# Six instead of ten attention units ahead of the first theta tile

## The diff under test

The list `order` is written anew up to the end of batch 1's mixer. Six units stand ahead of the first theta tile, and the end of the last two units stands between batch 0's theta tiles. Units 6 to 9 move behind the start of batch 0's mixer; one of the nine units that batch 0's loop then takes is left of batch 2 and goes on in the next loop. The item `tile` is divided: PE and DVE keep `tile`, and ACT's part becomes `xtail`, `x_hi` and `sines`, which have places of their own. Loads for the units behind `EARLY` are issued after the token weights'. Token weights 5 to 8 stand in one row behind `front` 1. The last six matmuls to keep PE warm are gone, and the two units whose values DVE copies are 4 and 5 instead of 6 to 9.

```diff
@@ -164,7 +164,7 @@
 
         psum = keep.enter_context(nc.psum_tensor("psum", [P, 8, 512], f32))
         SCORES, EARLY_SCORES, TURNED, VALUES = 0, 5, 2, 4
-        EARLY = 10
+        EARLY = GB
         FRONT = 2
         RING, WHOLE_RING = (5, 6, 7), (5, 6, 7, 0, 1, 2, 3, 4)
         SPARE = RING[-1]
@@ -213,7 +213,7 @@
             upto = min(upto, reached[follows[what]] if what in follows else NU)
             for k in range(reached[what], upto):
                 made.append((what, k))
-                if what in ("score", "value") and k + SLOTS < NU:
+                if what in ("score", "value") and k + SLOTS < NU and not EARLY <= k + SLOTS < EARLY + SLOTS:
                     made.append(("load_qk" if what == "score" else "load_v", k + SLOTS))
             reached[what] = max(reached[what], upto)
             return made
@@ -236,42 +236,53 @@
                     made.append(("load_w", j + ahead))
             return made
 
+        def tiled(b, s):
+            late = s + XS < NS
+            return ([("xtail", b)] if s == 0 else []) + ([("x_hi", b, s + XS)] if late else []) + [("tile", b, s), ("sines", b, s)] + ([("x_lo", b, s + XS)] if late else [])
+
+        def x(b, s):
+            return [("x_hi", b, s), ("x_lo", b, s)]
+
         order = [("load_qk", 0), ("load_qk", 1), ("load_qk", 2), ("load_v", 0), ("load_mask",), ("load_v", 1)]
-        order += step(0) + step(1) + [("load_v", 2), ("keep_warm", 7)] + step(2) + [("load_w", 0), ("load_w", 1), ("keep_warm", 4)]
-        order += step(3) + [("load_w", 2)] + step(4) + [("load_w", 3), ("load_w", 4)] + weigh("theta", 0, ahead=0)
-        order += step(5) + [("load_w", 5)] + weigh("theta", 1, ahead=0) + step(6) + [("load_w", 6)] + weigh("theta", 2, ahead=0)
-        order += step(7) + [("load_w", 7)] + weigh("theta", 3, ahead=0) + step(8) + [("load_w", 8)] + weigh("tok", 0, ahead=0)
-        order += step(9) + [("load_w", 9), ("x", 0, 0)] + drain(10) + [("load_w", 10)] + weigh("tok", 1, ahead=0)
-        order += [("load_w", 11), ("x", 0, 1), ("x", 0, 2)] + weigh("tok", 2, 3)
-        order += [("table",), ("keep_warm", 6), ("tile", 0, 0)] + weigh("tok", 4)
-        order += [("tile", 0, 1), ("rotate", 0, 0), ("split", 0, 0)] + weigh("tok", 5)
-        order += [("tile", 0, 2)] + drain(11) + [("rotate", 0, 1), ("split", 0, 1)] + weigh("tok", 6)
-        order += [("tile", 0, 3), ("rotate", 0, 2), ("split", 0, 2), ("front", 0)] + weigh("tok", 7)
-        order += [("tile", 0, 4), ("rotate", 0, 3), ("split", 0, 3), ("front", 1)] + weigh("tok", 8)
-        order += drain(12) + [("rotate", 0, 4), ("split", 0, 4)]
-        order += [("front", 2)] + drain(13) + [("front", 3)] + [("front", 4)]
+        order += step(0) + step(1) + [("load_v", 2), ("load_w", 0), ("keep_warm", 7)] + step(2) + [("load_w", 1), ("load_w", 2), ("keep_warm", 4)]
+        order += step(3) + [("load_w", 3)] + weigh("theta", 0, ahead=0) + step(4) + [("load_w", 4)] + weigh("theta", 1, ahead=0)
+        order += step(5) + [("load_w", 5)] + weigh("theta", 2, 3, ahead=0) + drain(6) + [("load_w", 6), ("load_w", 7)]
+        order += flow("turn", 5) + flow("value", 4) + x(0, 0) + [("table",), ("load_w", 8)] + weigh("tok", 0, ahead=0)
+        order += flow("value", 5) + x(0, 1) + [("x_hi", 0, 2), ("load_w", 9), ("tile", 0, 0)] + flow("turn", 6) + [("sines", 0, 0), ("x_lo", 0, 2)]
+        order += [("tile", 0, 1)] + flow("value", 6) + x(0, 3) + [("xtail", 0), ("rotate", 0, 0), ("sines", 0, 1), ("split", 0, 0)]
+        order += weigh("tok", 1, ahead=0) + [("load_w", 10), ("tile", 0, 2), ("rotate", 0, 1), ("x_hi", 0, 4), ("sines", 0, 2), ("split", 0, 1)]
+        order += weigh("tok", 2, ahead=0) + [("load_w", 11), ("tile", 0, 3), ("x_lo", 0, 4), ("rotate", 0, 2), ("sines", 0, 3), ("split", 0, 2)]
+        order += weigh("tok", 3, ahead=0) + [("load_w", 12), ("front", 0)] + weigh("tok", 4, ahead=0)
+        order += [("tile", 0, 4), ("rotate", 0, 3), ("sines", 0, 4), ("split", 0, 3), ("front", 1)]
+        order += [("load_qk", EARLY), ("load_v", EARLY), ("load_qk", EARLY + 1)] + weigh("tok", 5, 6, 7, 8, ahead=0)
+        order += [("rotate", 0, 4), ("split", 0, 4), ("front", 2), ("front", 3), ("front", 4)]
+        order += [("load_v", EARLY + 1), ("load_qk", EARLY + 2), ("load_v", EARLY + 2)]
+        order += [("load_w", j) for j in range(KD + NZ, KD + NZ + STAGES)]
         order += [("mix", 0, j) for j in range(FRONT)]
         at = EARLY
         for b in range(B - 1):
             n = b + 1
-            xs_of = [("x", n, s) for s in range(XS)]
+            xs_of = [item for s in range(XS) for item in x(n, s)]
             if b == 0:
-                order += step(at) + [("mix", b, 2)] + step(at + 1) + [("mix", b, 3)] + step(at + 2) + step(at + 3) + [("mix", b, 4)] + step(at + 4)
-                order += step(at + 5) + xs_of + [("mix", b, 5), ("tile", n, 0), ("tile", n, 1), ("rotate", n, 0), ("mix", b, 6)]
-                order += [("tile", n, 2), ("rotate", n, 1), ("tile", n, 3), ("rotate", n, 2), ("tile", n, 4), ("rotate", n, 3), ("rotate", n, 4)]
-                order += [("split", n, 0), ("mix", b, 7)]
+                order += step(at) + [("mix", b, 2)] + step(at + 1) + step(at + 2) + [("mix", b, 3)] + step(at + 3) + step(at + 4) + [("mix", b, 4)]
+                order += step(at + 5) + step(at + 6) + [("mix", b, 5)] + step(at + 7) + step(at + 8) + drain(at + 9)
+                order += xs_of + [("mix", b, 6)] + tiled(n, 0) + tiled(n, 1) + [("rotate", n, 0), ("mix", b, 7)]
+                order += tiled(n, 2) + [("rotate", n, 1)] + tiled(n, 3) + [("rotate", n, 2)] + tiled(n, 4) + [("rotate", n, 3), ("rotate", n, 4)]
+                order += [("split", n, 0)]
+                at += 9
             else:
                 order += step(at) + [("split", b, 1)] + step(at + 1) + [("split", b, 2), ("mix", b, 0)] + step(at + 2) + [("split", b, 3)]
-                order += [("mix", b, 1)] + step(at + 3) + [("mix", b, 2)]
-                order += step(at + 4) + step(at + 5) + xs_of + [("mix", b, 3), ("tile", n, 0), ("tile", n, 1), ("rotate", n, 0), ("mix", b, 4)]
+                order += [("mix", b, 1)] + step(at + 3) + (step(at + 4) if b == 1 else []) + [("mix", b, 2)]
+                at += b == 1
+                order += step(at + 4) + step(at + 5) + xs_of + [("mix", b, 3)] + tiled(n, 0) + tiled(n, 1) + [("rotate", n, 0), ("mix", b, 4)]
                 order += weigh("ch") if n == B - 1 else []
-                order += [("tile", n, 2), ("rotate", n, 1), ("tile", n, 3), ("rotate", n, 2), ("mix", b, 5), ("tile", n, 4), ("rotate", n, 3), ("mix", b, 6)]
+                order += tiled(n, 2) + [("rotate", n, 1)] + tiled(n, 3) + [("rotate", n, 2), ("mix", b, 5)] + tiled(n, 4) + [("rotate", n, 3), ("mix", b, 6)]
                 order += [("rotate", n, 4), ("split", n, 0)]
                 if n < B - 1:
                     order.append(("mix", b, 7))
                 else:
                     order += [("u", 0, 0), ("split", n, 1), ("mix", b, 7), ("u", 0, 1), ("split", n, 2), ("split", n, 3)] + weigh("out")
-            at += 6
+                at += 6
         order += [("channel", 0), ("u", 1, 0), ("u", 1, 1), ("o", 0)]
         order += [("mix", B - 1, j) for j in range(NB)]
         order += weigh("in") + weigh("sp") + [("load_bias",), ("channel", 1), ("u", 2, 0), ("u", 2, 1)]
@@ -287,7 +298,7 @@
 
 
 
-        ON_DVE = range(6, 10)
+        ON_DVE = range(4, 6)
 
 
         ups = [(b, s) for b in range(B) for s in ((0, 1, FULL, *range(2, FULL)) if b % 2 == 0 else range(FULL))]
@@ -638,15 +649,12 @@
                     exponentials(key[0])
                 if what == "value" and key[0] not in ON_DVE:
                     heads_over(key[0])
-                if what == "x":
+                if what == "x_hi":
                     x_hi(*key)
-                if what == "tile":
-                    b, s = key
-                    if s == 0:
-                        x_tail(b)
-                    if s + XS < NS:
-                        x_hi(b, s + XS)
-                    sines(b * NS + s)
+                if what == "xtail":
+                    x_tail(key[0])
+                if what == "sines":
+                    sines(key[0] * NS + key[1])
                 if what == "table":
                     nc.scalar.activation(warm[:, :], half_pi[:, :], ACT.Sin)
                 if what == "split":
@@ -824,13 +832,10 @@
                     sums(key[0])
                 if what == "value" and key[0] in ON_DVE:
                     heads_over(key[0])
-                if what == "x":
+                if what == "x_lo":
                     x_lo(key[0] * NS + key[1])
                 if what == "tile":
-                    b, s = key
-                    angle(b * NS + s)
-                    if s + XS < NS:
-                        x_lo(b * NS + s + XS)
+                    angle(key[0] * NS + key[1])
                 if what == "rotate":
                     rotate(key[0] * NS + key[1])
```

## What the kernel has to compute

```python
scores = scale * q @ k.T                  # 4 batches, 8 heads, 576 rows, 64 wide
attn = softmax(where(mask, scores, -1e9)) # window of 32; dilation 1 or 4
x = (attn @ v) -> (4, 576, 512)
theta = x @ w_theta
zr, zi = x * cos(theta), x * sin(theta)
y = w_tok_r @ zr + w_tok_i @ zi           # along the 576 tokens
u = x + y
u = u + relu(u @ w_ch)
...                                       # gated block: w_in, w_spatial, w_out
```

## Where the time went without the edit

| | before |
|---|---|
| time, median of 3 runs | 527.36 us (527.27 to 529.49) |
| span of the profiled execution | 525.7 us |
| PE busy | 507.4 us, 97% |
| DVE busy | 271.1 us, 52% |
| ACT busy | 228.4 us, 43% |
| POOL busy | 97.6 us, 19% |
| PE share of the chain that ended last | 89% |

### Profiler output for the unedited kernel

How to read it: one execution, slowest core, us unless ns; L and a number is a source line. 1 busy time by engine, 2 the same in 40 slices (tenths; PEclk the granted TensorE clock), 3 DMA queues, 4 the chain that set the end, 5 groups by cost and what they waited for, 6 DMA issues and landing times.

```text
span 525.7 us, 10133 instructions
## 1 busy us (share of the span) xinstructions
PE 507.4 (97%) x4279; PEld 460.0 (88%) x4281; DVE 271.1 (52%) x507; ACT 228.4 (43%) x401; POOL 97.6 (19%) x67
## 2 busy tenths in 40 slices
PE   7879899999999999999999999999999999999996
PEld 3668789889989989889999899898998989989995
DVE  5988368565755515576226726156261462806260
ACT  3788625567544745473016552314223036224221
POOL 1677813028200550304005000000000000000000
PEclk9999999999999999999999999999999999999999
DMA  8995334004400100202004000200002000020002
GB/s 271 323 272 146 117 123 143 1 19 150 134 2 1 46 24 1 80 2 81 1 1 153 24 1 0 81 2 0 1 1 99 2 2 0 1 82 0 1 8 93
DMA packets 14285, 32.73 MB, mean 62 GB/s; under 512 B 1696, under 2 KB 2080, under 8 KB 14240
## 3 DMA queue, kind: packets, MB, share of 16 engines
q1 hardware_dynamic: 13952, 31.79, 19.7%
q10 hardware_dynamic: 288, 0.30, 0.2%
HBM read 27.36 MB, written 4.72 MB: 61 GB/s over the span
## 4 chain that ended last, share of the span: by engine, by line
PE 89%; DVE 4%; DMA 2%; POOL 2%; ACT 1%; issue 1%; DVEq 0%
PE psum L916 27%; PE psum L918 26%; PE psum L917 26%; PE psum L908 2%; PE psum L895 2%; PE psum L882 2%; DMA vv<-v_dram 2%; PE psum L1002 2%; PE psum L946 1%; DVE probs L681 1%; DVE rowmax L677 1%; PE psum L875 1%; DMA near<-near_dram 1%; POOL z_lo L456 1%; POOL probs L445 1%
## 5 line engine op out<-in xcount | busy, mean ns | idle before, releaser
L916 PE MATMUL psum<-w_tok_hi,z_hi 128*128 128x288 f32 x288 | 87.3, 303 | 2.3 <-POOL z_lo L456 1.1
L917 PE MATMUL psum<-w_tok_lo,z_hi 128*128 128x288 f32 x288 | 84.8, 294 | 0.0
L918 PE MATMUL psum<-w_tok_hi,z_lo 128*128 128x288 f32 x288 | 84.8, 294 | 0.0
L916 PEld LDWEIGHTS psum<-w_tok_hi,z_hi 128*128 128x128 f32 x288 | 54.0, 188 | 3.9 <-issue 1.4
L917 PEld LDWEIGHTS psum<-w_tok_lo,z_hi 128*128 128x128 f32 x288 | 54.1, 188 | 0.0
L918 PEld LDWEIGHTS psum<-w_tok_hi,z_lo 128*128 128x128 f32 x288 | 54.0, 188 | 0.0
L456 POOL TENSOR_TENSOR z_lo<-trig,z_hi 128x1152 fp32r<-128x1152 f32 (+2 forms) x13 | 32.2, 2478 | 60.0 <-ACT z_hi L534 59.9
L743 DVE TENSOR_TENSOR xT<-psum,xT 128x288 f32<-128x288 f32 x32 | 14.5, 456 | 53.5 <-PE psum L918 53.5
L916 PE MATMUL psum<-u_hi,w_ch_hi 128*128 128x288 f32 x128 | 37.8, 295 | 1.2 <-DVE u_lo L754 1.2
L916 PE MATMUL psum<-w_sp_hi,vn_hi 128*128 128x288 f32 x128 | 38.5, 301 | 0.0
L917 PE MATMUL psum<-w_sp_lo,vn_hi 128*128 128x288 f32 x128 | 37.7, 295 | 0.0
(11 more groups left out here) (147 smaller groups left out, 1220.9 us busy)
## 6 DMA issues: line engine op xcount, KB each, us to landing
qk<-qk_dram SPq DMA_DIRECT2D x24, 416.0 KB, 4.8
vv<-v_dram SPq DMA_DIRECT2D x24, 288.0 KB, 4.3
stage<-w_dram SPq DMA_DIRECT2D x20, 256.0 KB, 3.0
out_dram<-result SPq DMA_DIRECT2D x16, 256.0 KB, 2.0
stage<-w_dram SPq DMA_DIRECT2D x14, 288.0 KB, 6.3
out_dram<-result SPq DMA_DIRECT2D x4, 128.0 KB, 2.3
bias<-w_dram SPq DMA_DIRECT2D x1, 288.0 KB, 2.7
near<-near_dram ACTq DMA_DIRECT2D x1, 224.0 KB, 4.1
```

Of the source, the lines that this page charges most:

```text
L916: nc.tensor.matmul(out, sh, mh, start=(first and i == 0), stop=False)
L917: nc.tensor.matmul(out, sh, ml, start=False, stop=False)
L918: last = nc.tensor.matmul(out, sl, mh, start=False, stop=(final and i == len(steps) - 1))
```

## Forecast, written ahead of the run

TensorE was taken to set the time after the first 65 us: 9.0 us of moved units, less a head ending 6.6 us earlier, plus 0.6 us for batch 1's theta tiles, gave 530.4 us, likely 525.0 to 534.0 us.

## Measured

The changed kernel takes 543.91 us in the median of four runs (542.44 to 545.84), against 527.50 us for the kernel before (527.27 to 529.49). The ratio is 1.03, with a 95% interval of 1.0267 to 1.0333: slower by 16.4 us. The traced execution has a span of 543.1 us, against 525.7 us before. These are lines of its page: the span, and in 40 equal slices the busy tenths of TensorE and GpSimd and the granted clock of TensorE.

What follows compares the result with a forecast made beforehand.

Steps and rivals of the forecast that it cites:

- A unit holds TensorE for 2.25 us, so 9.0 us in all.: Four attention units moved from the head among batch 0's mixer products hold TensorE 2.25 us each, 9.0 us in all.
- Theta starts 10.8 us earlier.: In the head: theta may start behind the fourth unit's values and x's split, at 25.5 us instead of 36.27 us.
- I keep that length: In the head: from theta's start to the fourth tile's z_hi stays 21.8 us, putting z_hi at 47.3 us.
- Three more weights between the last two splits add 4.2 us.: At the head's end: GpSimd has four token weights there instead of one; three at 1.39 us add 4.2 us.
- 0.6 us for batch 1's theta tiles.: Behind the head: these tiles have fewer products between them to hide their chain, adding 0.6 us.
- The strongest way to the other side: In the head: sines run sooner, GpSimd's backlog is done by z_hi; 524.5 us (chance of over 0.5% faster: 0.22).

## Looking back

### Why the prediction was right in direction and wrong in size

I forecast 530.4 us, 3.0 us slower, and the kernel became 16.4 us slower, far outside my range of 525.0 to 534.0 us. Two stretches matter. The head is all up to the first attention score behind the two products that are built up tile by tile; the stretch behind it goes on to batch 2's first theta matmul. The main cause is that four units of attention, 4 x 2.25 = 9.0 us of TensorE time, moved behind the head while the head ended only 0.8 us earlier (2.6 us in a second trace), because GpSimd's work from the first split on (the low parts of five splits and of eight token weights), 22.4 us without a gap, sets its end. The second cause lies behind the head: dependent chains stand bare there and cost 5.9 us of new waits and 2.6 us at half clock. 9.0 - 0.8 + 5.9 + 2.6 = 16.7 us, against 17.4 us between the spans; 0.7 us is not told apart. My sum was 9.0 - 6.6 + 0.6 = 3.0 us. So it missed 5.8 us in the head and 7.9 us behind it.

- **"A unit holds TensorE for 2.25 us, so 9.0 us in all."** The price held: 2.25 us after as before. It is not all of it, though. With most of the TensorE work of the four units left out (5.0 us of it), only 2.3 us came out of the stretch in which they stand, because a unit that directly follows another waits for the vector engine to take the scores.

- **"Theta starts 10.8 us earlier."** Nearly right: 9.2 us, at 26.73 us where I had estimated 25.5 us. The values that I let it follow ended at 24.4 us, and the copy and the two parts of the split of x took until 26.6 us.

- **"I keep that length": 21.8 us from theta's start to the fourth tile's high part (z_hi).** This step failed. It took 26.3 us, and the fourth z_hi no longer led to the head's end. I kept the length because ScalarE and GpSimd were nearly full in that stretch before; TensorE was too, for 10.00 of 10 us in the same window, and what each was full of changed. About 3 us were lost ahead of the first z_hi (13.3 us from the first theta matmul instead of 10.2 us), of which 2.2 us was the first theta tile at half clock; in the second trace, at full clock, 0.9 us was lost there, and what lost it was not tested. Another 1.0 us was lost from the first z_hi to the fourth, where TensorE waited 1.71 us for a token weight that stands behind the first split in GpSimd's row. The remaining 0.35 us is my reading: the chain lists the first theta matmul from 36.27 us, and it started at 35.92 us. From its first split on GpSimd ran without a gap, with eight token weights instead of four, and it had sat idle for 12.0 us just ahead of it, with these weights waiting behind the split. So the length to add up was that from theta to the first z_hi and then GpSimd's row. With three of the weights moved into the idle time, and nothing else changed, the first score behind the head came at 59.65 us instead of 63.28 us and the kernel took 539.02 us.

- **"Three more weights between the last two splits add 4.2 us."** Right: 11.1 us instead of 6.8 us from the fourth z_hi to the head's end. But the head then ended at 64.1 us, not at 58.3 us, since the step before was off by 4.5 us and the start by 1.2 us.

- **"0.6 us for batch 1's theta tiles."** The mechanism was right and the size was not: it was 6.2 us. Waits of 3.3 and 0.9 us stand where the kernel before waited 0.6 us, and batch 1's first product lost 2.6 us at half clock. The order puts three theta tiles, four transposed tiles and two units' scores one after another on TensorE. The last tile's sines and products on ScalarE and the vector engine, up to 127.4 us, stand ahead of the work that the second score waits for, and no product covers them. With batch 0's last product put back behind the theta tiles the stretch lost 4.0 us, the clock stayed full there and the kernel took 538.83 us.

- **What the sum did not have.** Units that follow each other directly wait for the vector engine, ScalarE or GpSimd while the pipeline of units fills: 1.68, 0.23, 0.62 and 0.66 us, 2.3 us more than the 0.89 us of the kernel before, where a product stood between the first three units. And the clock: it was 1.0 in every window that I read before, and I took it for a constant, though the change removed six warm matmuls and opened gaps. With eleven warm matmuls put back ahead of theta the kernel still took 542.94 us.

- **"The strongest way to the other side": the head ends near 53 us.** No run came near it. The earliest end, counted as in my sum at the start of the copies that close the head, was at 58.4 us, with three of the token weights moved ahead. GpSimd did not do its backlog by z_hi, since the order held the weights behind the first split. The 524.5 us that I gave for it also left out the 0.6 us of batch 1's theta tiles.

With the three edits together, warm matmuls, early token weights and the product behind theta, the kernel took 536.33 us, still 8.3 us above the kernel before. That is what the order with six units costs even then: in the traces, 9.0 us of unit work and some 6 us of waits and clock behind a head that ends 6.0 us earlier.

### What to carry to other kernels

Work that is moved out of a stretch pays only if the stretch gets shorter by as much, so add up the row of each engine that the stretch releases, from its first release to its end, in the new order: a stretch that started 9.2 us earlier ended 0.8 us earlier, mostly because the in-order row of one helper engine was 22.4 us long and had 12.0 us of idle time just ahead of it, and in part because 2.2 us were lost to a lower clock. Large independent products are the cover of the dependent chains; where one of 3.7 us is moved away from a chain, price the chain bare. And look in the changed order for places where two items of the same pipeline follow each other: here they ran at the pace of the vector engine, and leaving out 5.0 us of work on TensorE, the busiest engine, gave back 2.3 us.

### What the runs showed of the hardware

The granted clock of TensorE fell to 0.50, which is 1.2 GHz, behind its longest waits: in the changed kernel TensorE waited 2.85 us for GpSimd up to 52.9 us, and the clock was 0.50 from 54 to 62 us; after the wait of 3.33 us that ended at 129.0 us it was 0.54 from 130 to 137 us, and with batch 0's last product put back behind batch 1's theta tiles this wait was gone and the clock stayed at 1.00. The Trainium skill, page "TensorE: Matmul & The Clock Gate", section "HAM oscillation — how this bites in real kernels", says that a kernel that waits for data between its groups of matmuls is throttled again and starts the next group cold; the trace agrees behind these two waits, with one product at 6.3 instead of 3.7 us. The fall at 25 us in the same trace had no such wait ahead of it: the longest there was 1.39 us.

I had not expected the clock to differ between executions of one kernel by this much. Eight untouched executions of the changed kernel fall into two groups: four with a mean granted clock of 0.991 and spans of 540.5 to 541.0 us, and four with 0.978 and spans of 543.1 to 544.2 us. Of each group one was traced, and they differ in the first theta tile, which took 5.1 us at half clock in one (26.73 to 31.83 us) and 2.9 us in the other (27.14 to 29.99 us), behind the same work; its matmuls were 632 ns long (median) in the first. The two groups differ by some 3 us in span. The kernel before varies too: its fourteen executions beside the experiments had mean granted clocks of 0.992 to 1.000 and spans of 525.2 to 531.4 us. Small effects of an order that leaves gaps are therefore not to be read from one trace. Why the same gap lowers the clock in one execution and not in another stays open.
